# A three-stage kernel on one core: both expert weights split into two parts, relus moved from VectorE to ScalarE, blocks joined without GpSimd's drain

**Trace summary.** One profiled execution on the slowest core, in us unless ns is written; L12 is line 12 of the kernel. 1 busy time (PEld: TensorE's weight loads), 2 busy tenths in 40 slices (PEclk: granted clock), 3 DMA queues, 4 the chain that ended last, 5 costly groups with the idle time before them and its releaser, 6 DMA issues. The chain is left out here.

```text
span 1017.8 us, 17016 instructions
## 1 busy us (share of the span) xinstructions
PE 929.1 (91%) x5856; PEld 692.9 (68%) x5857; DVE 645.9 (63%) x1299; ACT 486.1 (48%) x775; POOL 211.4 (21%) x218
## 2 busy tenths in 40 slices
PE   5999999999999941999999999999939999999996
PEld 3666766766676731677777777777528879788895
DVE  6888687687858322788787777777425525345252
ACT  4767566566646411666566666566224213132120
POOL 1313042133213032112222222222003104040000
PEclk9999999899989955899999999999969999999999
DMA  5222224123311812313553355301050020110101
GB/s 138 68 71 77 54 61 104 53 68 67 125 42 17 220 46 70 139 41 129 194 205 134 117 207 207 113 30 39 1 203 1 1 94 1 41 53 1 47 1 46
DMA packets 44213, 84.69 MB, mean 83 GB/s; under 512 B 8492, under 2 KB 17068, under 8 KB 43888
## 3 DMA queue, kind: packets, MB, share of 16 engines
q1 hardware_dynamic: 37408, 71.95, 23.0%
q0 software_dynamic: 5584, 9.74, 2.9%
q10 hardware_dynamic: 1152, 2.10, 0.7%
HBM read 71.34 MB, written 16.09 MB: 86 GB/s over the span
## 5 line engine op out<-in xcount | busy, mean ns | idle before, releaser
L1038 DVE TENSOR_TENSOR up_low<-w,up_high 128x1024 fp32r<-128x1024 f32 x100 | 119.9, 1219 | 70.8 <-ACT up_high L981 70.6
L439 ACT COPY probs_t<-ps_ring 128x512 f32<-128x512 f32 (+1 forms) x192 | 104.4, 560 | 86.8 <-PE ps_ring L494 60.0
L600 DVE TENSOR_REDUCE max_tau<-ps_s 128x1 f32<-128x576 f32 x144 | 107.6, 748 | 50.2 <-PE ps_s L471 46.5
L981 ACT CAST up_high<-w 128x1024 fp32r x100 | 104.7, 1049 | 66.9 <-PE ps_h L1119 47.0
L390 ACT ACTIVATE w<-ps_s,max_tau 128x576 f32<-128x576 f32 x144 | 107.5, 746 | 25.2 <-DVE max_tau L600 24.8
L525 PE MATMUL ps_ring<-probs_t,v_pair 128*64 128x144 f32 x1280 | 95.3, 298 | 0.9 <-ACT probs_t L439 0.9
L1153 PE MATMUL ps_y<-w,hidden_whole 128*128 x200 | 90.0, 592 | 0.0
L525 PEld LDWEIGHTS ps_ring<-probs_t,v_pair 128*64 128x64 f32 x1280 | 78.5, 141 | 11.8 <-issue 10.2
L1117 PE MATMUL ps_h<-up_high,x_slot_t_high 128*128 128x512 f32 x200 | 82.1, 410 | 2.6 <-DVE x_slot_t_low L1046 2.6
L1118 PE MATMUL ps_h<-up_low,x_slot_t_high 128*128 128x512 f32 x200 | 79.7, 398 | 0.0
L1119 PE MATMUL ps_h<-up_high,x_slot_t_low 128*128 128x512 f32 x200 | 79.7, 398 | 0.0
(11 more groups left out here) (211 smaller groups left out, 2001.8 us busy)
## 6 DMA issues: line engine op xcount, KB each, us to landing
w<-in_w SPq DMA_DIRECT2D x16, 2048.0 KB, 9.6
w<-in_q SPq DMA_DIRECT2D x32, 288.0 KB, 4.3
v_pair<-in_v SPq DMA_DIRECT2D x16, 256.0 KB, 2.7
x_rows_dram<-w SPq DMA_DIRECT2D x4, 1024.0 KB, 4.4
y<-y_rows_dram SPq DMA_DIRECT2D x4, 1024.0 KB, 5.4
out<-y SPq DMA_DIRECT2D x4, 1024.0 KB, 4.2
w<-in_k SPq DMA_DIRECT2D x8, 432.0 KB, 5.2
k_buf<-in_k SPq DMA_DIRECT2D x8, 432.0 KB, 5.0
```

Of the source, the lines that this page charges most:

```text
L439: nc.scalar.copy(out, src).then_inc(evacuated, 1)
L600: nc.vector.tensor_reduce(max_tau[:, n % 4, 0:1], scores(n), AX_XY, ALU.max, negate=True).then_inc(maxed, 1)
L981: nc.scalar.copy(up_parts[0][j][:], raw_up(e, j)).then_inc(up_high, 1)
L1038: nc.vector.tensor_tensor(up_parts[1][j][:], raw_up(e, j), up_parts[0][j][:].bitcast(F32), ALU.subtract).then_inc(up_low, 1)
```

**Starting point.**

| | us |
|---|---|
| median of 3 executions | 1020.06 (1017.68 to 1022.18) |
| profiled execution, its own time | 1019.45 |
| its span in the profile | 1017.8 |

**Task.**

```python
def _moe_ref(x, w_gate, w_local, w1, w2):
    ...
            e = fresh_e
            ...
            h = np.maximum(x[b, s] @ w1[e], 0.0)
            out[b, s] = p[e] * (h @ w2[e])

def reference(**kwargs):
    ...
    attn_out = _attn_ref(**attn_kwargs)
    ...
    x = _moe_ref(x=x, **moe_kwargs)
    return _moe2_ref(x=x, **moe2_kwargs)
```

**Change tried.**

`SPLIT_DOWN` goes from 2 to 4, so that all four pieces of the down weight, and both halves of the hidden tile, are split into high and low parts and the plain fp32 matmuls go away. The relus and the copy of the finished output out of PSUM go from VectorE to ScalarE, whose order of work in a slot is rewritten to alternate with them. The three blocks are opened with `no_gpsimd_drain=True`.

```diff
-    block = ctx.enter_context(nc.Block())
+    block = ctx.enter_context(nc.Block(no_gpsimd_drain=True))
...
-SPLIT_DOWN = 2
+SPLIT_DOWN = 4
...
     @block.scalar
...
+        def relu(s, half):
+
+            act.wait_ge(up_used, UP * s + 2 * half + 2)
+            nc.scalar.activation(hidden[:, 512 * half:512 * half + 512], ps_h[:, half, :], ACT.Relu).then_inc(relu_done, 1)
+
+        def y_evacuate(s, i, turn):
+
+            act.wait_ge(down_done, s + 1)
+            if not (isinstance(s, int) and s < BUFS):
+                act.wait_ge(scattered[i % BUFS], 16 * round_of(turn, i))
+            nc.scalar.copy(y_slot[i % BUFS][:], ps_y[:]).then_inc(y_out, 1)
...
         def body(s, i, turn):
             if not is_last(s):
-                up_highs(s + 1, False)
+                e_next = up_expert(s + 1)
+            for half in range(2):
+                if not is_last(s):
+                    for j in range(2 * half, 2 * half + 2):
+                        up_high_part(s + 1, j, e_next, False)
+                relu(s, half)
+            if not is_last(s):
                 x_evacuate(s + 1)
-            down_highs(s)
-            hidden_evacuate(s, 0)
-            hidden_evacuate(s, 1)
+            e = down_expert(s)
+            for half in range(2):
+                for j in range(2 * half, 2 * half + 2):
+                    down_high_part(s, j, e)
+                if half == 1 and not (isinstance(s, int) and s == 0):
+                    y_evacuate(s - 1, i - 1, turn)
+                hidden_evacuate(s, half)
...
     @block.vector
...
         def body(s, i, turn):
             if not is_last(s):
                 e_next = expert_of(dve, s + 1)
-                low_up(s + 1, 0, e_next)
-            relu(s, 0)
-            if not is_last(s):
-                low_up(s + 1, 1, e_next)
-                low_up(s + 1, 2, e_next)
-            relu(s, 1)
-            if not is_last(s):
-                low_up(s + 1, 3, e_next)
+                for j in range(UP):
+                    low_up(s + 1, j, e_next)
                 x_low(s + 1)
...
             if split_halves == 2:
                 hidden_low(s, 1)
-            if not (isinstance(s, int) and s == 0):
-                y_evacuate(s - 1, i - 1, turn)
```

More of the change, by code:

```diff
@@ L970, in split_high, with up_high_part, up_expert @@
             nc.scalar.copy(dense["high"][:, piece_cols(turn, n)], piece[:]).then_inc(high_done, 1)
-        def up_highs(s, first):
+        def up_high_part(s, j, e, first):
+            if not first:
+                act.wait_ge(up_used, UP * (s - 1) + j + 1)
+                act.sem_inc(passed, 1)
+            nc.scalar.copy(up_parts[0][j][:], raw_up(e, j)).then_inc(up_high, 1)
+        def up_expert(s):
             e = expert_of(act, s)
@@ L976, in up_highs, with down_expert @@
             act.sem_inc(passed, 1)
[L977 to L983, removed]
+            return e
+        def down_expert(s):
             e = expert_of(act, s)
@@ L987, in down_highs, with down_high_part @@
             act.sem_inc(passed, 1)
-            for j in range(SPLIT_DOWN):
-                if not (isinstance(s, int) and s == 0):
[L990 to L995, removed]
+            return e
+        def down_high_part(s, j, e):
+            if not (isinstance(s, int) and s == 0):
+                if j < DOWN - 1:
+                    act.wait_ge(down_used, (DOWN - 1) * (s - 1) + j + 1)
+                else:
+                    act.wait_ge(down_done, s)
+                act.sem_inc(passed, 1)
+            nc.scalar.copy(down_parts[0][j][:], raw_down(e, j)).then_inc(down_high, 1)
+        def relu(s, half):
[6 more added lines that the diff above has]
+            nc.scalar.copy(y_slot[i % BUFS][:], ps_y[:]).then_inc(y_out, 1)
         def x_evacuate(s):
@@ L1008, in hidden_evacuate @@
             nc.scalar.copy(out.rearrange("p c t -> p (c t)"), ps_ht[:, half, :]).then_inc(h_out, 1)
-        up_highs(0, True)
+        first_expert = up_expert(0)
+        for j in range(UP):
+            up_high_part(0, j, first_expert, True)
         x_evacuate(0)
@@ L1023, in body @@
                 split_high(turn, i // 2 - 1)
-        slots(act, body)
+        slots(act, body, first_turn_apart=True)
+        y_evacuate(SLOTS - 1, TURN, WHOLE - 1)
     @block.vector
@@ L1053, in hidden_low @@
                                     hidden_t[0][:, part, :].rearrange("p c t -> p (c t)").bitcast(F32), ALU.subtract).then_inc(h_split, 1)
[L1055 to L1065, removed]
         e0 = expert_of(dve, 0)
@@ L1090, in body @@
                 hidden_low(s, 1)
-            if not (isinstance(s, int) and s == 0):
-                y_evacuate(s - 1, i - 1, turn)
             if i in (2, 4):
                 split_low(turn, i // 2 - 1)
-        slots(dve, body, first_turn_apart=True)
-        y_evacuate(SLOTS - 1, TURN, WHOLE - 1)
+        slots(dve, body)
     @block.tensor
```

**Estimate beforehand.** The prediction took TensorE to bound the expert stage. Its terms were 1020 - 12 (experts) - 8 (drains) + 1 (first and last slot) = 1001, put at 1000 us, with 987 to 1008 as the range.

**Outcome.** Faster: a run takes 3.0% less time than it did.

The kernel after takes 989.61 us (median, 984.70 to 993.73), against 1020.2 us of the kernel before on the same chip: a ratio of 0.9704 with a 95% interval of 0.9676 to 0.9732. It is 30.6 us faster. The profiled execution took 993.73 us, the longest of them.

A forecast was written before the change was run, and what follows sets the result against it.

The forecast's parts named there:

- The two halves of the down product differ by 0.5 us, so the change saves 12 us: Expert slots: split half 3.30 us, plain fp32 half 3.79 us; making both split saves about 0.5 us in 25 slots, 12 us.
- The plain half is the longer one: Down product in an expert slot: the plain fp32 half with its transposes takes 3.79 us, the split half 3.30 us.
- TensorE stays the limit, if closely: Expert stage: TensorE still sets the slot after the change, at 12.5 us, as the work of VectorE and ScalarE fits.
- VectorE comes to 11.5 us a slot and ScalarE to 11.9: Expert slot after the change: VectorE's work goes from 10.4 to some 11.5 us, ScalarE's from 8.0 to some 11.9 us.
- The other side: VectorE keeps its idle 2.6 us and a slot lasts 14.1 us: Expert slots: VectorE and ScalarE wait for each other in turn, giving 1040 us; chance of slower 0.06.
- The drains cost 8 us at the two meetings: Where the stages meet, GpSimd idles 12.6 and 8.0 us; dropping its drains saves an estimated 8 us for both together.
- About 1 us goes back at the first and last slot: First and last expert slot: longer chains on ScalarE and VectorE are not covered, costing about 1 us.

**Why the prediction was right, and what it had too small.**

The direction and its reason were right. The main cause of the 30.6 us is in the experts: with the second half of the down product split like the first, TensorE's slot went from 13.0 to 12.3 us, 25 x 0.70 = 17.5 us, of which the stage shows 16.9 us (335.0 to 318.1). The second cause is GpSimd's drain, 8 us. The time came out 10 us below the 1000 us forecast; the forecast had the gain in the experts too small, and the rest of the 10 us lies between executions.

- *The two halves of the down product differ by 0.5 us, so the change saves 12 us.* This is the term that was mis-sized: a slot saves 0.70 us in the mean, and 0.73 us between the slot of before and the slot of after whose rows were read. The forecast kept a split half at the 3.30 us of the kernel before; after the change the two halves take 3.18 and 3.21 us. So of the 0.73 us, 3.79 - 3.21 = 0.58 us is the half that was changed (546.24 to 549.45 after). Another 3.30 - 3.18 = 0.12 us lies in the half that was not (543.06 to 546.24), and 0.03 us in the rest of the slot. The forecast took the unchanged half as it stood next to plain fp32 matmuls. The four transposes between the halves took 570.04 - 569.61 = 0.43 us there, up to the first fp32 matmul, and take 546.24 - 545.89 = 0.35 us ahead of a split one. The row of these transposes before, where the first fp32 matmul starts at 570.04:

```profile
569.61 0.60 PE L1111 MATMUL ps_ht<-ident,hidden 128*128 128x128 f32 x4
```

- *The plain half is the longer one.* Right, because plain fp32 is dearer than three split matmuls. Before the change the plain half ran from 570.04 to the next transposes at 573.48, eight records of 0.43 us, two for each plain matmul, so 0.86 us a matmul; three split ones at 0.23 us make 0.69 us. In the Trainium skill the page "FP8 and Floating Point Precision", section "TensorE Precision Notes", counts four passes through the array for a true fp32 product. The trace agrees roughly: 0.86 is 3.8 times 0.23.
- *TensorE stays the limit, if closely.* Right, and shown from both sides. With 8 of TensorE's matmuls of a slot taken out of the kernel after, 1.8 us, the slot fell from 12.3 to 11.1 us in the mean (966.0 us for the kernel), and VectorE, then busy for 48.75 of 50 us, held it there. With the relus and the output copy left on VectorE, the same matmuls made the kernel slower than before, 1031.45 us and a ratio of 1.0157 to it: VectorE was then busy for 48.70 of 50 us and the slots were 13.4 us. Moved alone, without the split, the relus and the copy changed nothing (ratio 1.0000, 0.9971 to 1.0029). So the moves earn nothing by themselves; they make the room without which the split is a loss.
- *VectorE comes to 11.5 us a slot and ScalarE to 11.9.* VectorE's sum was right, ScalarE's too high by 0.8 us: over twelve slots of the kernel after they work 11.4 and 11.1 us a slot (before 10.3 and 8.0 us). The sum added whole durations, but instructions back to back start closer than they last, which explains a part of the 0.8 us: in ScalarE's timeline after, a cast of 1.05 us starts at 555.36 and its successor at 556.31, 0.95 us later.
- *The other side: VectorE keeps its idle 2.6 us and a slot lasts 14.1 us.* It did not keep it. Its idle time before was for the most part a wait for ScalarE's high parts of the up weight, and ScalarE for the most part waited for TensorE to let the old ones go, as these two lines of the page before show. As VectorE got more to do, it idled for (148.30 - 136.75) / 12 = 1.0 us a slot in twelve slots of the kernel after, against (156.16 - 123.08) / 12 = 2.8 us before.

```profile
L1038 DVE TENSOR_TENSOR up_low<-w,up_high 128x1024 fp32r<-128x1024 f32 x100 | 119.9, 1219 | 70.8 <-ACT up_high L981 70.6
L981 ACT CAST up_high<-w 128x1024 fp32r x100 | 104.7, 1049 | 66.9 <-PE ps_h L1119 47.0
```

- *The drains cost 8 us at the two meetings.* The sum was right, 1.5 + 6.7 us, and with the drains put back into the kernel after, its two meetings were 8.0 us longer again. It was a guess all the same: of GpSimd's 12.6 us of idle time at the first meeting the drain was 1.7 us and the wait for its index scatter 8.8 us, while of the 8.0 us at the second the drain was 6.4 us.
- *About 1 us goes back at the first and last slot.* The 17.5 - 16.9 = 0.6 us that the stage falls short looks like it, but is something else: one slot in the middle took 12.89 us, because ScalarE stood still in it for 4.21 us. The first two slots and the stretch from the last up product to the end of the stage took 46.2 us before and 44.2 us after, 2.0 us less, where three slots at 0.70 us make 2.1; so only 0.1 us went back there. With the drains put back they took 45.4 us, and 1.3 us went back. The size was thus not settled, and its reason was not tested.

These terms make 25 us, and the two profiles differ by 25.7 us. The other 5 us of the medians' difference lie between executions: the profiled one of the kernel after was 4.1 us above its median, that of before 0.75 us below. They were not traced, but the times go with TensorE's granted clock, as the mean of a whole execution: in the kernel after it was 0.957 in the profiled execution and 0.965 in the shortest (984.70 us), and in the 13 executions of the kernel before that were timed beside the experiments 0.962 in the shortest (1013.39 us) and 0.953 in the longest (1023.18 us).

**What to carry to other kernels.**

When the engine that sets a stage gets a shorter chain, add up first what the other engines must do in the shorter period, and move work between them in the same change: here the split alone lost 1.6%, the moves alone gained nothing, and both together gained 17 us. To price a matmul form, compare a stretch that has only that form around it, since neighbours of another form can lengthen it: here four transposes took 0.43 us ahead of plain fp32 matmuls and 0.35 us ahead of split ones. And look at the ends of a stage for sequencer records: an idle engine behind a finished DMA can be in a drain, and what it does elsewhere in the kernel does not tell how long that drain is.

**What the runs showed of the hardware that was not expected.**

- GpSimd's drain has no fixed price: 1.71 us behind the attention, 6.43 us behind the experts, 1.50 us behind the MLP, the same to 0.01 us in every kernel traced with it. What it waits for was not tried.
- The index scatter of the attention is seen as done late. Its last instruction ended at 380.05 + 0.91 = 380.96 us in the kernel after, and the wait on its semaphore passed at 389.91 us, 9 us later, when the last increment had come at 389.89; the scatter of the last slot's output rows ended at 719.36 and its wait passed at 720.51 us, 1.2 us later. That wait is most of GpSimd's idle time at the first meeting, with or without the drain. Why it is so long stays open.
- The attention's code was the same in all kernels, and its last matmul ended between 367.2 and 378.0 us. Between 20 and 360 us TensorE's granted clock, at its upper level of 2.4 GHz with short stretches at the lower of 1.2 GHz, was 0.99 of the upper one in the two kernels where it was shorter (the moves alone, and the kernel after with its drains put back) and 0.97 in the four where it was longer. A few us between single executions of this kernel are therefore no sign of a change.
